# A table of slots per stage, the first softplus pair in plain fp32, own buffers for the second pair, and weight splits on GpSimd

**Profiler page.** One profiled execution on the slowest core, in us unless ns is written; L12 is line 12 of the kernel. 1 busy time (PEld: TensorE's weight loads), 2 busy tenths in 40 slices (PEclk: granted clock), 3 DMA queues, 4 the chain that ended last, 5 costly groups with the idle time before them and its releaser, 6 DMA issues.

```text
span 850.0 us, 11104 instructions
## 1 busy us (share of the span) xinstructions
PE 765.1 (90%) x4436; PEld 670.0 (79%) x4436; DVE 378.8 (45%) x698; ACT 348.2 (41%) x646; POOL 87.1 (10%) x44
## 2 busy tenths in 40 slices
PE   1575989789799799799999999999999999999996
PEld 0464989789788798799998787787887877877874
DVE  5778656567657567644763212212222122122122
ACT  7665675666665855654752311131112311111110
POOL 0000000000000000000332400043012511010110
PEclk9996988999899998999999999999999999999998
DMA  9401101101101100000314102300032000000111
GB/s 315 155 1 56 39 20 38 38 5 53 38 1 57 38 1 20 1 1 1 122 30 145 43 1 69 105 1 13 0 97 77 1 12 13 1 13 0 50 38 40
DMA packets 41488, 37.15 MB, mean 44 GB/s; under 512 B 2808, under 2 KB 39896, under 8 KB 41432
## 3 DMA queue, kind: packets, MB, share of 16 engines
q1 hardware_dynamic: 41432, 36.39, 13.6%
HBM read 33.98 MB, written 2.38 MB: 43 GB/s over the span
## 4 chain that ended last, share of the span: by engine, by line
PE 68%; DVE 13%; ACT 11%; issue 6%; SPq 1%; DMA 1%; ACTq 0%; DVEq 0%
PE h_bank L1044 9%; PE h_bank L1046 9%; PE h_bank L1045 9%; PE x_bank L1078 7%; PE x_bank L1072 7%; PE x_bank L1069 7%; PE o_s L1069 3%; PE o_s L1072 3%; PE o_s L1078 3%; PE x_bank L949 2%; PE x_bank L1009 2%; PE x_bank L1003 2%; DVE yo L871 2%; DVE sp L840 2%; DVE t L699 2%
## 5 line engine op out<-in xcount | busy, mean ns | idle before, releaser
L1044 PE MATMUL h_bank<-xh,wl 128*128 128x256 f32 (+1 forms) x576 | 204.0, 354 | 7.3 <-DVE sp L845 7.2
L893 DVE SCALAR_TENSOR_TENSOR gel<-h_bank,geh 128x512 fp32r<-128x512 f32 x96 | 66.4, 692 | 307.5 <-ACT geh L687 307.5
L1046 PE MATMUL h_bank<-xh,wh 128*128 128x256 f32 (+1 forms) x576 | 196.7, 341 | 0.0
L1045 PE MATMUL h_bank<-xl,wh 128*128 128x256 f32 (+1 forms) x576 | 196.5, 341 | 0.0
L687 ACT ACTIVATE geh<-h_bank 128x512 fp32r<-128x512 f32 x96 | 57.4, 598 | 315.6 <-PE x_bank L1078 308.8
L1044 PEld LDWEIGHTS h_bank<-xh,wl 128*128 128x128 f32 x576 | 112.2, 195 | 21.5 <-DVE sp L845 7.3
L1045 PEld LDWEIGHTS h_bank<-xl,wh 128*128 128x128 f32 x576 | 112.2, 195 | 12.5 <-issue 0.3
L1046 PEld LDWEIGHTS h_bank<-xh,wh 128*128 128x128 f32 x576 | 112.0, 194 | 11.3
L546 POOL TENSOR_TENSOR wl<-w_raw,wh 128x768 fp32r<-128x768 f32 x32 | 58.9, 1843 | 576.7 <-ACT wh L662 576.7
L1069 PE MATMUL x_bank<-geh,wl 128*128 128x512 f32 x276 | 84.4, 401 | 2.8
L678 ACT ACTIVATE sp<-sp 128x256 f32<-128x256 f32 x96 | 40.0, 417 | 114.0 <-DVE sp L840 113.5
(11 more groups left out here) (112 smaller groups left out, 950.8 us busy)
## 6 DMA issues: line engine op xcount, KB each, us to landing
w_raw<-weights SPq DMA_DIRECT2D x96, 192.0 KB, 3.4
share<-shares SPq DMA_DIRECT2D x12, 256.0 KB, 3.2
b_ai<-im_rows SPq DMA_DIRECT2D x5, 384.0 KB, 3.4
b_ar<-re_rows SPq DMA_DIRECT2D x5, 384.0 KB, 3.7
b_k<-k_rows SPq DMA_DIRECT2D x5, 384.0 KB, 3.3
b_q<-q_rows SPq DMA_DIRECT2D x5, 384.0 KB, 3.9
b_v<-v_rows SPq DMA_DIRECT2D x5, 384.0 KB, 3.2
out_t<-acc SPq DMA_DIRECT2D x8, 192.0 KB, 2.4
```

The lines of the kernel that those rows point to most:

```text
L893: dve.scalar_tensor_tensor(gel[:, g % NG, :], h_bank[g % NH][:], 0.0, geh[:, g % NG, :].bitcast(F32), ALU.max, ALU.subtract).then_inc(ge_l ...
L1044: pe.matmul(dst, w_l[:, k, :], xh[:, k, cols], start=k == 0, stop=False)
L1045: pe.matmul(dst, w_h[:, k, :], xl[:, k, cols], start=False, stop=False)
L1046: mm = pe.matmul(dst, w_h[:, k, :], xh[:, k, cols], start=False, stop=k == KC - 1)
```

**Old kernel.**

- time, median of 3 runs: 849.63 us (848.66 to 852.19)
- the profiled execution: its time, its span: 852.25 us, 850.0 us
- busy PE, DVE, ACT, POOL: 765.1, 378.8, 348.2, 87.1 us
- the chain that ended last, by engine: PE 68%, DVE 13%, ACT 11%, issue 6%
- first pair's and other softplus matmuls, L1044, 128x256: 276 records, mean 320 ns
- weight split on POOL, L546, 128x768: 32, mean 1843 ns
- idle PE ahead of L1069 (second layer), behind DVE xl L884: 12.0 us

**Reference program.**

```python
def _attn_ref(q, k, v, a_re, a_im):          # (2, 8, 768, 48): batch, heads, steps, width
    mag = np.sqrt(a_re * a_re + a_im * a_im)
    scale = np.minimum(mag, 0.999) / (mag + 1e-06)
    a_re_n, a_im_n = (a_re * scale, a_im * scale)
    for t in range(S):
        new_re = ar * S_re - ai * S_im
        new_im = ar * S_im + ai * S_re
        S_re, S_im = (new_re + einsum(k[t], v[t]), new_im)
        y[:, :, t] = np.einsum('bhd,bhde->bhe', q[:, :, t], S_re)

def _moe_ref(x, w_in, w_out):                # x: (1536, 384), d_ff 2048
    h = x @ w_in
    g = np.maximum(h, 0.0) + np.log1p(np.exp(-np.abs(h)))
    return g @ w_out

def _moe2_ref(x, domain_probs, w1, w2):      # 4 experts, d_ff 1024
    p = domain_probs / (domain_probs.sum(-1, keepdims=True) + 1e-09)
    for e in range(E):
        out += p[:, e:e + 1] * (np.maximum(x @ w1[e], 0.0) @ w2[e])
    return out
```

**Change tried.** The two numbers that placed the stages (30 slots ahead, stages 0 to 28) become a table for each pair that gives each operation its own stage, with a lead of 56, 72, 52, 36, 36 and 36 slots. The second pair works in buffers of its own, so that it runs beside the first. The first pair's 16 softplus tiles multiply the raw fp32 weights and raw fp32 inputs. Of the 16 softplus weights nine high halves are then made before slot 0 and seven in slots 14 to 28; the low halves, which lie over the raw weights, are made by POOL once the first pair's tile has used the raw ones. The result of a softplus pair is copied out of PSUM in two parts by ACT and DVE, and split from that copy later.

```diff
-LEAD = 30
-SPAN = 29
+LEADS = (56, 72, 52, 36, 36, 36)
...
-HI_STAGE = (3, 3, 6, 8, 10, 11, 12, 15, 15, 19, 20, 22, 23, 24, 25, 26)
-LO_STAGE = (6, 6, 9, 11, 11, 13, 18, 19, 20, 22, 23, 24, 26, 27, 28, 29)
+STAGES = dict(
+    sq=2, m2=3, lnm2=3, rmag=3, mag0=4, magerr=4, lneps=5, mag=6, halfmin=6, absre=6, logr=6, den=6, row_l=7, lnden=6,
...
+HI_SLOT = (-46, -35, -34, -29, -25, -18, -10, -8, -6, 14, 15, 15, 21, 23, 24, 28)
+LO_SLOT = (3, 6, 6, 7, 9, 9, 9, 12, 14, 16, 17, 20, 25, 25, 28, 29)
...
+        spare_h = sb("spare_h", [P, KC * TOK], F32, spare)
...
+            xl_raw[:, i, PT:PT + B * DM].rearrange("p (b d) -> p b d", b=B) for i in range(KC)]
...
+        def work(p):
+            return second if p == 1 else (t0, t1, t2, t3, growth, b_q, b_ar, b_ai, b_k)
...
+            stages = [(p, g - SF * p + LEADS[p]) for p in range(PAIRS)]
+            return [(p, s) for p, s in stages if 0 <= s < LEADS[p] + LAG]
...
             def lo_piece(j):
                 pool.wait_ge(w_hi, j + 1)
+                if j < RING:
+                    pool.wait_ge(o_done, j + 1)
                 pool.tensor_tensor(wl[:, j % RING, :], w_raw[:, j % RING, :], wh[:, j % RING, :].bitcast(F32),
-                                   ALU.subtract).then_inc(we_lo, 1)
+                                   ALU.subtract).then_inc(we_lo if j >= RING else w_lo, 1)
...
-            for g in range(S_TILES - RING, TILES):
+            for g in range(TILES):
+                for j in LO_AT.get(g, ()):
+                    lo_piece(j)
...
-                    act.copy(xh[:, :, p * PT:(p + 1) * PT], rows(o_s[:, 0:KC * PT])).then_inc(x2_hi, 1)
+                    act.copy(xl_raw[:, 0:2, p * PT:(p + 1) * PT], o_s[:, 0:2 * PT].rearrange("p (k t) -> p k t", k=2)
+                             ).then_inc(x2_raw, 1)
...
+                    dve.tensor_copy(xl_raw[:, 2, p * PT:(p + 1) * PT], o_s[:, 2 * PT:3 * PT]).then_inc(x2_raw, 1)
...
                 for k in range(KC):
+                    if g < SF:
+                        mm = pe.matmul(dst, first_of(w_raw, j)[:, k, :], xl_raw[:, k, cols], start=k == 0,
+                                       stop=k == KC - 1)
+                        continue
                     pe.matmul(dst, w_l[:, k, :], xh[:, k, cols], start=k == 0, stop=False)
...
+                if g < SF:
+                    pe.wait_ge(h_read, g + 1)
+                    for i in range(KC):
+                        mm = pe.matmul(dst[i], second_of(w_raw, j)[:, i * P:(i + 1) * P], g_raw[:, g % NG, :],
+                                       start=f == 0 and first[i], stop=f == n_f - 1, skip_group_check=True)
+                    mm.then_inc(o_done, 1)
+                    return
```

More of the change, by code:

```diff
@@ L117, in build @@
         am = sb("am", [P, H, P], F32, att)
+        ys_of = [sp[:].rearrange("p i t -> p (i t)")[:, c * DM:(c + 1) * DM] for c in range(B)]
         ys = am[:, 0:KC, :].rearrange("p h t -> p (h t)")
@@ L121, in build @@
         att.close()
+        second = [spare_h[:, i * B * DM:(i + 1) * B * DM].rearrange("p (b d) -> p b d", b=B) for i in range(6)] + [
+            xl_raw[:, i, PT:PT + B * DM].rearrange("p (b d) -> p b d", b=B) for i in range(KC)]
         exp_ = ExitStack()
@@ L180, in parts, with steps @@
             return ((slice(0, 1), 1), (slice(1, 2), 2)) if p == 0 else ((slice(0, 2), p + 2),)
+        def steps(p, s, name):
+            if p:
+                return parts(p) if at(p, s, name) else ()
+            return [part for c, part in enumerate(parts(p)) if at(p, s, name, c)]
         def wait(eng, name, count):
@@ L458, in load @@
                 for cs, _n in parts(p):
-                    sy.dma_start(t[:, cs, :], pair[:, cs, :]).then_inc(done[f"{name}{cs.start}"], 16)
+                    sy.dma_start(t[:, cs, :], pair[:, cs, :]).then_inc(
+                        done[f"{name}{cs.start if p == 0 else 2 if p == 1 else 0}"], 16)
             def attention(p, s):
+                w0, _, _, _, _, w_q, w_ar, w_ai, w_k = work(p)
                 if s == 0 and p == 0:
                     for c in range(B):
-                        for t, src, name in ((b_ar, ar, "ld_ar"), (b_ai, ai, "ld_ai")):
+                        for t, src, name in ((w_ar, ar, "ld_ar"), (w_ai, ai, "ld_ai")):
@@ L480, in attention @@
[L480 to L487, removed]
+                if s == 8 and p == 1:
+                    load(w_k, kn, 1, "ld_k")
+                    load(w_q, qn, 1, "ld_q")
@@ L573, in attention @@
             def attention(p, s):
[L574 to L584, removed]
+                w0, w1, w2, w3, w_g, _, w_ar, w_ai, _ = work(p)
@@ new lines, in attention @@
+                for cs, n in steps(p, s, "sq"):
+                    landed(act, "ld_ar", p, cs)
+                    wait(act, "sin", before(p))
+                    wait(act, "absf", before2(p))
+                    if p > 1:
+                        act.wait_ge(done["end_p"], 16 * (p if p > 2 else 1))
+                    act.activation(w0[:, cs, :], w_ar[:, cs, :], ACT.Square).then_inc(done["re2"], 1)
+                    landed(act, "ld_ai", p, cs)
+                    wait(act, "cos", before(p))
+                    act.activation(w1[:, cs, :], w_ai[:, cs, :], ACT.Square).then_inc(done["im2"], 1)
@@ L585, in attention @@
+                for cs, n in steps(p, s, "lnm2"):
                     if p == 0:
                         act.wait_ge(loaded_c, 16)
[L587 to L599, removed]
@@ new lines, in attention @@
+                for cs, n in steps(p, s, "absre"):
+                    wait(act, "magerr", n)
+                    wait(act, "lneps", n)
+                    act.activation(w_g[:, cs, :], w_ar[:, cs, :], ACT.Abs).then_inc(done["absre"], 1)
+                for cs, n in steps(p, s, "lnden"):
+                    wait(act, "den", n)
+                    act.activation(w2[:, cs, :], w0[:, cs, :], ACT.Ln).then_inc(done["lnden"], 1)
+                for cs, n in steps(p, s, "rden0"):
+                    wait(act, "lnden", n)
+                    act.activation(w2[:, cs, :], w2[:, cs, :], ACT.Exp, scale=-1.0).then_inc(done["rden0"], 1)
@@ new lines, in attention @@
+                for c in range(B):
+                    if at(p, s, "e_l", c):
+                        b_l = bank_of(p - 1, 7 + c)
+                        wait(act, "sum_l", 2 * p + c + 1)
+                        wait(act, "den", c + 1 if p == 0 else p + 2)
+                        act.activation(w_g[:, c, :], b_l[:, 0:DM], ACT.Exp, scale=-1.0).then_inc(done["exp_nl"], 1)
+                        act.activation(w3[:, c, :], b_l[:, 0:DM], ACT.Exp).then_inc(done["exp_l"], 1)
+                for c in range(B):
+                    if at(p, s, "end_l", c):
+                        b_l = bank_of(p - 1, 7 + c)
+                        act.copy(row_l[FIRST:FIRST + 1, c, :], b_l[LAST:LAST + 1, 0:DM]).then_inc(done["end_l"], 1)
@@ new lines, in attention @@
+                if at(p, s, "trig"):
+                    trig()
+                for cs, n in steps(p, s, "atan"):
+                    wait(act, "tan", n)
+                    act.activation(w0[:, cs, :], w0[:, cs, :], ACT.Arctan, scale=-1.0).then_inc(done["atan"], 1)
+                if p and at(p, s, "sin"):
+                    trig()
+                for cs, n in steps(p, s, "sin"):
+                    wait(act, "absf", 2 * p + cs.stop)
+                    wait(act, "q_e", n)
+                    wait(act, "q_im", before2(p))
+                    wait(act, "k_im", before2(p))
+                    if p == PAIRS - 1:
+                        act.wait_ge(decay_check, 1)
+                    act.activation(w3[:, cs, :], w0[:, cs, :], ACT.Sin, scale=TWO_PI).then_inc(done["sin"], 1)
+                    wait(act, "rden", n)
+                    act.activation(w2[:, cs, :], w1[:, cs, :], ACT.Sin, bias=half_pi, scale=-TWO_PI
+                                   ).then_inc(done["cos"], 1)
@@ L660, in hi_piece @@
+                if at(p, s, "log") or p and at(p, s, "sin"):
+                    natlog()
             def hi_piece(j):
@@ L756, in attention @@
-                if s == 9:
-                    for cs, n in parts(p):
-                        dve.tensor_scalar(b_ar[:, cs, :], b_ar[:, cs, :], 0.0, -2.0 / PI, ALU.is_lt, ALU.mult
-                                          ).then_inc(done["neg"], 1)
+                w0, w1, w2, w3, w_g, w_q, w_ar, w_ai, w_k = work(p)
+                for cs, n in steps(p, s, "m2"):
+                    wait(dve, "im2", n)
+                    dve.tensor_tensor(w0[:, cs, :], w0[:, cs, :], w1[:, cs, :], ALU.add).then_inc(done["m2"], 1)
@@ new lines, in attention @@
+                for cs, n in steps(p, s, "mag0"):
+                    wait(dve, "rmag", n)
+                    wait(dve, "m2", n)
+                    dve.tensor_tensor(w0[:, cs, :], w0[:, cs, :], w_g[:, cs, :], ALU.mult
+                                      ).then_inc(done["mag0"], 1)
+                for cs, n in steps(p, s, "magerr"):
```

(142 more changed lines are left out.)

460 lines of the change are left out of this document (211 added, 249 removed).

**Estimate beforehand.** The prediction took TensorE to bound the kernel nearly everywhere, the change acting where it does not. It summed 849.6 - 13 (start) + 8 (fp32) - 3 (first pair's idle) - 5 (later pairs) = 837 us, 80% range 822 to 852 us.

**Outcome.** Change in run time: -6.0%.

| | before | after |
|---|---|---|
| time, median | 849.41 us (848.66 to 852.19, 4 runs) | 798.81 us (798.49 to 800.0, 4 runs) |
| ratio, 95% interval | | 0.9401 (0.9378 to 0.9425) |
| span of the profiled run | 850.0 us | 796.7 us |
| busy PE, DVE, ACT, POOL | 765.1, 378.8, 348.2, 87.1 us | 742.5, 374.5, 341.5, 119.2 us |

The kernel is 6.0% faster, 50.6 us where 12.6 us were forecast.

The account below looks back on a forecast made before the run.

Parts of the forecast that it names:

- The later pairs return 1 us each, 5 us in all: Five later softplus pairs: slot table, split PSUM copy and VectorE freed of splits return 1 us of TensorE idle each.
- The first tile at 60 us, 13 us earlier: Start of the kernel: first softplus tile begins at 60 us instead of 72.86 us, with weight splits dropped there; 13 us gained.
- fp32 costs 0.49 us a tile, 8 us in all, and 3 us come back: First pair's sixteen tiles: fp32 matmuls add 8 us; early second-pair chain with own buffers returns 3 of 10.7 us idle.
- The splits on GpSimd stay hidden, and VectorE is freed of them: Sixteen POOL weight splits, 1.84 us each, 29 us in all, spread over some 26 slots, should cost no time.
- The copy of a finished pair out of PSUM returns a part: Later pairs: the split copy out of PSUM was one of three sources of the 1 us returned in each of five.
- Both chains on VectorE could hold the first tile at 71 us: Rival at the start: interleaved chains hold the first tile, fp32 costs 8 us, no idle returns: 856 us; slower overall 0.13.

**Why the prediction was wrong.**

The main cause of the 50.6 us is the table of slots in the steady pairs. With the later pairs' attention stages put back to their old places, and all else of the change kept, the kernel took 832.3 us, 33.5 us more than the 798.8 us. With only the chunks' products (transposes, scores and values) put back, together with the sums that need their PSUM banks and the operations between these, it took 835.4 us. The old table put a pair's transposes, scores and values into 10 slots of every 16 and left six bare. The new one spreads them from 17 to 2 slots ahead of the pair's tiles, over 15 slots of 16.

How the old places cost time is read from rows. With the old stages back, TensorE waited in the third to fifth pair for ScalarE's copies between transpose and score, 5.7 and 5.0 us, and 3.2 us for VectorE's row of the running sum; in one wait of 2.0 us the copy stood behind a tile's softplus step, and that behind 2.9 us of the next pair's elementwise chain on VectorE. With only the chunks' products and what goes with them back, it waited 8.0 us for the softplus of tiles: in bare slots VectorE was full with elementwise work (6.22 of 6.36 us) while TensorE ran out of tiles, and in full ones VectorE stood without a tile, for 4.81 us in one case. After the change TensorE waited 2.0 us there in all. What the runs show by themselves is narrower: the places of the chunks, with the operations moved along with them, make the difference, and the split of the heads does not (800.1 us with each value product in one slot again). The longer lead of the elementwise chains kept none of the gain by itself; whether the gain needs it was not tried.

- *The later pairs return 1 us each, 5 us in all.* This is the step that failed. They returned 38.6 us: 5.1, 12.4, 13.6 and 8.0 us for the second to fifth pair, and nothing (0.6 us more) for the sixth. The 1 us was set against an idle time of 5 us of 56, from a window from 128 to 184 us, which doesn't fall on a pair. Cut at the pairs, the third and fourth had 7.5 and 6.5 us of idle in 68 us. In the third to fifth pair 16.3 of 18.3 us of idle went, 5.4 us a pair instead of 1.
- *The clock was left out,* a term put at nothing without a reason. The row of that window had a granted clock of 0.93, and only idle time was counted. In the third to fifth pair it was 0.90 to 0.94 before, which means 12 to 20% of a stretch at 1.2 GHz. It rose to 1.00 when the waits went, and TensorE's busy time there fell by 17.8 us, as much as the 16.3 us of idle itself; by the clocks and the lengths of the stretches an estimate of at most 15.6 us of that is the clock's. With the old stages put back it fell to 0.95 again in two of the three and 0.94 in the third, so it belongs to the schedule.
- *The first tile at 60 us, 13 us earlier.* It started at 54.3 us, 18.6 us earlier, but VectorE and TensorE then had the second pair's products and transposes ahead of the tiles, and the first softplus Exp on ScalarE came 13.7 us earlier. That the sum had 13 us right is luck: the start was put 5.7 us too late, and its gain was counted whole.
- *fp32 costs 0.49 us a tile, 8 us in all, and 3 us come back.* Six fp32 matmuls took 2.66 us, where 2.64 us was the estimate. But the first pair's stretch got 2.0 us shorter, not 5 us longer: in it the clock rose from 0.87 to 1.00, and idle TensorE fell from 6.4 to 3.6 us. The 10.7 us of idle from which 3 us were to come back belonged to a window that began 6.4 us ahead of the first tile, and 4.2 us of them were the start's, counted there already. The size of the 2.0 us is loose: in two executions that run the same work there, with later parts changed, the stretch took 65.4 and 66.3 us. What fp32 for the first pair costs in the end was not tried by itself.
- *The splits on GpSimd stay hidden, and VectorE is freed of them.* They don't, and it isn't. With the low halves on VectorE instead, the kernel took 793.8 us, 5.0 us less. VectorE was busy for 93.7 us in the first two pairs with the splits and 93.8 us without: the 15.1 us that the splits take there were given back as longer VectorE instructions, a product of 0.55 us taking 1.87 us beside a split. The Trainium skill, "SBUF — State Buffer", in "SBUF: two separate sides", has VectorE instructions with two SBUF inputs and GpSimd instructions that read SBUF take turns at a shared pair of ports, an exclusive lock held for a whole instruction. The trace agrees: the product that took 1.87 us has two SBUF inputs, and ended 0.41 us after the split did.
- *The copy of a finished pair out of PSUM returns a part.* With the old copy and the old order of a slot put back alone the kernel took 804.4 us, 5.6 us more, of which 3.7 us lie in the third to fifth pair. In the kernel before TensorE waited up to 2.8 us at such a copy; with the new table around it the old copy made it wait 3.5 us at four of them, and the clock was 1.00 in the third to fifth pair.
- *Both chains on VectorE could hold the first tile at 71 us.* They didn't: it started at 54.3 us, and this way to 856 us did not arise.

The old places of the stages and the old copy out of PSUM don't add up: 33.5 and 5.6 us alone, 35.5 us together. What remains of the 50.6 us, some 15 us, is the start for the most part: with both put back the first ScalarE Exp of a softplus tile still came 13.0 us earlier than in the kernel before, and the first two pairs took 3.8 us less. How much of the clock in a pair is due to the length of single waits and how much to their number stays open: in the kernel before, the second pair had 7.5 us of idle at a clock of 0.97, and the third as much at 0.92.

**What to carry to other kernels.**

Where one engine takes turns between a pipeline of tiles and side work, count the side work of each slot, on every engine. Spread over 15 of 16 slots it rode along here; packed into 10 or 11, it made the engines, each of which takes its program in order, wait for one another. Cut the windows at the stages of the work, and where the granted clock is under 1.00 count that share of the matmul time as gain to be had as well as the idle time. An elementwise job moved to GpSimd was not free here, since VectorE's instructions with two SBUF inputs became longer beside it; compare VectorE's busy time over the same work, not its instruction count.

**What the runs showed of the hardware.**

In the third to fifth pair of the kernel before no wait of PE was longer than 2.8 us, and still the granted clock was 0.90 to 0.94 there. It was also low in a stretch in which PE was busy throughout: three windows of the fourth pair read

```profile
288.00:294.00 6.00, 4.46 (x26) 4.43 (x27) 1.35 (x2) 2.90 (x6) 0.00 (x0) 0.72 0.08 31
294.00:300.00 6.00, 6.00 (x59) 6.00 (x57) 4.33 (x9) 3.02 (x6) 0.00 (x0) 1.00 0.00 0
300.00:306.00 6.00, 6.00 (x42) 6.00 (x42) 4.17 (x9) 2.15 (x6) 0.00 (x0) 0.73 0.01 3
```

The third window has no idle time at all and a clock of 0.73; PE had been idle for 4.3 of the 12 us up to 294 us. In the kernel after, no such window of the fourth pair is under 1.00. And a VectorE instruction of 0.55 us took 1.87 us beside a GpSimd split, while the sixteen softplus splits themselves took 2.0 us in the mean on GpSimd, against 1.84 us for the experts' splits before: the price shows in VectorE's rows and hardly in GpSimd's.
